# Fixed instruction orders for two units in place of one, and idle products ahead of the first scores

## What was changed

The written-out orders now reach to the end of unit 1, 32 steps in place of 16, and the first 16 are written anew. In TensorE's list the scores S0.3 of unit 1 stand behind H.13 and P.9, where they stood behind H.10 and P.6; those of unit 2 (S0.6) stand behind H.24; before, they came from the table at step 20. For the units from 3 on the tables have new starting steps. Eighteen float32 products of the identity and the mask, into a bank that nothing has used yet, stand ahead of the first scores; they wait for the operation qc.0 of VectorE, and nobody reads them. The first prep operation of a unit on ScalarE waits for qc and kc of the unit before, and the second for qs and ks, where the first used to wait for all of them. The number of products, and all else that is computed, is the same.

```diff
-PREP_START = {2: (4.0, 0.45), 3: (19.0, 0.7), 4: (32.0, 0.75), 5: (47.0, 0.95)}
-CHUNK_START = {2: (20.0, 2.4), 3: (32.5, 3.5), 4: (48.5, 3.5), 5: (65.5, 3.6)}
+FIRST_UNITS = 2
+FIRST_STEPS = FIRST_UNITS * FT
+
+PREP_START = {3: (18.5, 0.55), 4: (34.5, 0.65), 5: (48.0, 1.0), 6: (62.5, 0.9)}
+CHUNK_START = {3: (35.5, 3.0), 4: (49.5, 3.8), 5: (65.0, 3.8), 6: (81.5, 3.8)}
...
-    for u in range(2, NU):
+    for u in range(FIRST_UNITS + 1, NU):
...
 FIRST_DVE = """
-sq.0 r.0 t.0 mc.0 s.0 r.1 t.1 lscan.0 s.1 sgn.0 clamp.0 h1.0 lcarry.0 least.0 bad.0 h2.0 sq.1 pscan.0 sq.2 mc.1 sgn.1 wrap1.0 qd.0
-wrap2.0 r.2 pcarry.0 t.2 kd.0 h1.1 s.2 mc.2 lscan.1 h2.1 kc.0 sgn.2 qc.0 ks.0 pscan.1 clamp.1 qs.0 h1.2 wrap1.1 lcarry.1 least.1
...
-flag.2 sgn.3 S1.2 h1.3 h2.3 lscan.3 Y0.2 pscan.3 clamp.3 wrap1.3 add.0 lcarry.3 least.3 bad.3 hi.0 W add.1 wrap2.3 lo.0 pcarry.3
-hi.1 add.2 kd.3 lo.1 W hi.2 add.3 lo.2 qd.3 add.4 hi.3 W lo.3 kc.3 hi.4 ks.3 lo.4 qc.3 add.5 qs.3 hi.5 add.6 W hi.6 lo.5 W G0.2
...
-add.17
+sq.0 mc.0 r.0 t.0 s.0 lscan.0 sq.1 clamp.0 sgn.0 h1.0 lcarry.0 least.0 bad.0 h2.0 qd.0 pscan.0 mc.1 wrap1.0 kd.0 wrap2.0 sq.2 r.1
+pcarry.0 t.1 mc.2 lscan.1 s.1 clamp.1 qc.0 kc.0 sgn.1 ks.0 qs.0 h1.1 r.2 lcarry.1 least.1 bad.1 t.2 h2.1 s.2 pscan.1 sgn.2 wrap1.1
+qd.1 wrap2.1 kd.1 pcarry.1 lscan.2 h1.2 clamp.2 qc.1 lcarry.2 least.2 bad.2 kc.1 h2.2 S0.0 S1.0 flag.0 qd.2 ks.1 qs.1 pscan.2 kd.2
...
+W hi.1 hi.2 lo.1 qd.3 kc.3 lo.2 W qc.3 add.3 hi.3 W lo.3 add.4 W add.5 hi.4 W lo.4 W hi.5 W add.6 lo.5 ks.3 hi.6 qs.3 lo.6 add.7
...
+add.17 ks.4 add.18 hi.17 lo.17 r.5 hi.18 lo.18 add.19 hi.19 sq.5 lo.19 t.5 add.20 mc.5 hi.20 add.21 lo.20 hi.21 s.5 lscan.5 add.22
...
+hi.27 lo.27 qd.5 qc.5 add.28 hi.28 add.29 hi.29 lo.28 add.30 lo.29 add.31 hi.30 lo.30 hi.31 lo.31 add.32 hi.32 lo.32 add.33 G0.8
...
+sq_re.0 abs_re.0 sq_im.0 ln_re.0 ln_w.0 inv_re.0 sq_re.1 inv_mag.0 ln_eps.0 sq_im.1 TRIG atan.0 EXP exp_up.0 abs_re.1 exp_down.0
+ln_re.1 ln_w.1 abs_re.2 sq_re.2 ln_re.2 sq_im.2 inv_re.1 inv_mag.1 ln_w.2 ln_eps.1 abs_turn.0 TRIG cos.0 atan.1 sin.0 EXP inv_re.2
...
+ln_re.5 inv_re.5 sp1.19 sp2.19 sp3.19 sq_im.5 sq_re.5 sp1.20 sp2.20 sp3.20 ln_w.5 sp1.21 sp2.21 sp3.21 inv_mag.5 ln_eps.5 sp1.22
...
 FIRST_PE = """
-S0.0 S1.0 T0.0 T1.0 Y0.0 G0.0 S0.1 S1.1 T0.1 T1.1 Y0.1 G0.1 S0.2 S1.2 T0.2 T1.2 Y0.2 H.0 H.1 H.2 H.3 H.4 P.0 H.5 G0.2 P.1 P.2 H.6
-P.3 H.7 P.4 H.8 H.9 P.5 H.10 P.6 S0.3 P.7 S1.3 H.11 T0.3 T1.3 Y0.3 G0.3 H.12 P.8 S0.4 H.13 S1.4 P.9 T0.4 P.10 T1.4 Y0.4 H.14 P.11
-G0.4 S0.5 S1.5 P.12 Y0.5 H.15 H.16 P.13 P.14 P.15 H.17 H.18
+warm.18 S0.0 S1.0 T0.0 T1.0 Y0.0 G0.0 S0.1 S1.1 T0.1 T1.1 Y0.1 G0.1 S0.2 S1.2 T0.2 T1.2 Y0.2 G0.2 H.0 H.1 H.2 H.3 P.0 H.4 P.1 H.5 P.2 H.6
+P.3 H.7 P.4 H.8 P.5 H.9 P.6 H.10 P.7 H.11 P.8 H.12 P.9 H.13 S0.3 S1.3 T0.3 H.14 T1.3 Y0.3 G0.3 H.15 S0.4 S1.4 T0.4 P.10 T1.4 Y0.4
+P.11 G0.4 S0.5 S1.5 P.12 Y0.5 P.13 H.16 P.14 P.15 H.17 H.18 P.16 H.19 H.20 P.17 H.21 P.18 H.22 P.19 H.23 P.20 H.24 S0.6 S1.6 T0.6
+H.25 T1.6 Y0.6 G0.6 P.21 S0.7 S1.7 P.22 T0.7 T1.7 Y0.7 G0.7 H.26 S0.8 S1.8 T0.8 P.23 T1.8 Y0.8 H.27 P.24 H.28 P.25 H.29 P.26 H.30
+P.27 H.31 P.28 H.32 P.29 P.30 P.31 H.33 H.34 G0.8
 """.split()
 
 FIRST_SP = """
-W qk.0 W const v.0 v.1 v.2 W W a.1 W qc.0 qs.0 qc.1 W qs.1 general.0 v.3 qc.2 W qs.2 general.1 qk.1 W v.4 W a.2 general.2 W W W W
-W v.5 qc.3 W qs.3 qk.2 W general.3 v.6 general.4 v.7 general.5 v.8
+W qk.0 W const v.0 v.1 v.2 W W W qc.0 qs.0 a.1 qc.1 general.0 qs.1 W qc.2 v.3 W qs.2 general.1 W qk.1 v.4 W general.2 W a.2 v.5 W
+W qc.3 W W qs.3 W W qk.2 a.3 general.3 v.6 general.4 v.7 general.5 v.8 qc.4 qs.4 stores.0 qk.3 general.6 v.9 general.7 v.10
+general.8 v.11
 """.split()
...
-    return [(max(at, float(FT)), what) for at, what in times if len(what) == 3 or f"{what[0]}.{what[1] + CH - 1}" not in first]
+    return [(max(at, float(FIRST_STEPS)), what) for at, what in times if len(what) == 3 or f"{what[0]}.{what[1] + CH - 1}" not in first]
...
+                elif what == "stores":
+                    stores(int(at[0]), y1)
...
                         for before in passes_of(u - 1):
-                            act.wait_ge(prep[before], len(DVE_OPS))
+                            act.wait_ge(prep[before], max(dve_n(part, before) for part in ("qc", "kc")))
                     last = A(z, a_r, ACT.Abs)
                 elif what == "ln_re":
                     acted("abs_re")
+                    for before in passes_of(u - 1) if u > 0 else ():
+                        act.wait_ge(prep[before], max(dve_n(part, before) for part in ("qs", "ks")))
                     last = A(x, z, ACT.Ln, bias=tiny[:, 0:1])
...
+                elif what == "move":
+                    move_acc(int(at[0]))
...
-            for step in range(FT, STEPS1 + STEPS2):
+            for step in range(FIRST_STEPS, STEPS1 + STEPS2):
...
+            def warm_up(n):
+
+                pe.wait_ge(prep[0], dve_n("qc", 0))
+                for i in range(n):
+                    MM(hps[0][:, 0:P], c_ident[:, :], c_upto[:, :], start=True, stop=True)
+
             pe.wait_ge(const_loaded, 48)
             for name in FIRST_PE:
                 what, at = name.split(".")
-                if what == "H":
+                if what == "warm":
+                    warm_up(int(at))
+                elif what == "H":
...
-            for step in range(FT, STEPS1 + STEPS2):
+            for step in range(FIRST_STEPS, STEPS1 + STEPS2):
```

More of the change, by code:

```diff
@@ L142 @@
 FIRST_DVE = """
-sq.0 r.0 t.0 mc.0 s.0 r.1 t.1 lscan.0 s.1 sgn.0 clamp.0 h1.0 lcarry.0 least.0 bad.0 h2.0 sq.1 pscan.0 sq.2 mc.1 sgn.1 wrap1.0 qd.0
-wrap2.0 r.2 pcarry.0 t.2 kd.0 h1.1 s.2 mc.2 lscan.1 h2.1 kc.0 sgn.2 qc.0 ks.0 pscan.1 clamp.1 qs.0 h1.2 wrap1.1 lcarry.1 least.1
-bad.1 wrap2.1 h2.2 qd.1 pcarry.1 kd.1 lscan.2 pscan.2 clamp.2 kc.1 lcarry.2 least.2 bad.2 qc.1 W wrap1.2 S0.0 S1.0 flag.0 qs.1
-ks.1 wrap2.2 qd.2 pcarry.2 kd.2 W kc.2 Y0.0 G0.0 ks.2 qc.2 W qs.2 W S0.1 S1.1 flag.1 W r.3 sq.3 t.3 mc.3 Y0.1 s.3 G0.1 W S0.2
@@ L147 @@
-flag.2 sgn.3 S1.2 h1.3 h2.3 lscan.3 Y0.2 pscan.3 clamp.3 wrap1.3 add.0 lcarry.3 least.3 bad.3 hi.0 W add.1 wrap2.3 lo.0 pcarry.3
-hi.1 add.2 kd.3 lo.1 W hi.2 add.3 lo.2 qd.3 add.4 hi.3 W lo.3 kc.3 hi.4 ks.3 lo.4 qc.3 add.5 qs.3 hi.5 add.6 W hi.6 lo.5 W G0.2
-add.7 W lo.6 W hi.7 r.4 lo.7 sq.4 add.8 S0.3 flag.3 W S1.3 hi.8 t.4 add.9 W mc.4 lo.8 W s.4 Y0.3 add.10 hi.9 add.11 lo.9 hi.10
-lo.10 G0.3 S0.4 lscan.4 sgn.4 S1.4 hi.11 h1.4 lo.11 h2.4 add.12 Y0.4 hi.12 pscan.4 G0.4 lo.12 clamp.4 S0.5 S1.5 wrap1.4 lcarry.4
@@ L151 @@
-least.4 bad.4 wrap2.4 add.13 Y0.5 add.14 hi.13 pcarry.4 hi.14 lo.13 kd.4 lo.14 add.15 add.16 hi.15 lo.15 hi.16 lo.16 kc.4 ks.4
-add.17
+sq.0 mc.0 r.0 t.0 s.0 lscan.0 sq.1 clamp.0 sgn.0 h1.0 lcarry.0 least.0 bad.0 h2.0 qd.0 pscan.0 mc.1 wrap1.0 kd.0 wrap2.0 sq.2 r.1
+pcarry.0 t.1 mc.2 lscan.1 s.1 clamp.1 qc.0 kc.0 sgn.1 ks.0 qs.0 h1.1 r.2 lcarry.1 least.1 bad.1 t.2 h2.1 s.2 pscan.1 sgn.2 wrap1.1
+qd.1 wrap2.1 kd.1 pcarry.1 lscan.2 h1.2 clamp.2 qc.1 lcarry.2 least.2 bad.2 kc.1 h2.2 S0.0 S1.0 flag.0 qd.2 ks.1 qs.1 pscan.2 kd.2
@@ new lines @@
+wrap1.2 wrap2.2 pcarry.2 Y0.0 W qc.2 kc.2 W G0.0 qs.2 ks.2 S0.1 S1.1 flag.1 W W sq.3 r.3 mc.3 Y0.1 t.3 G0.1 s.3 S0.2 flag.2 S1.2
+lscan.3 sgn.3 clamp.3 h1.3 Y0.2 lcarry.3 least.3 bad.3 G0.2 h2.3 pscan.3 kd.3 add.0 wrap1.3 hi.0 wrap2.3 lo.0 pcarry.3 add.1 add.2
+W hi.1 hi.2 lo.1 qd.3 kc.3 lo.2 W qc.3 add.3 hi.3 W lo.3 add.4 W add.5 hi.4 W lo.4 W hi.5 W add.6 lo.5 ks.3 hi.6 qs.3 lo.6 add.7
+hi.7 sq.4 add.8 lo.7 W hi.8 r.4 lo.8 add.9 mc.4 hi.9 t.4 lo.9 add.10 s.4 add.11 hi.10 W lo.10 sgn.4 W h1.4 S0.3 flag.3 S1.3
@@ new lines @@
+lscan.4 add.12 hi.11 W W G0.3 Y0.3 h2.4 S0.4 clamp.4 lo.11 lcarry.4 least.4 bad.4 S1.4 pscan.4 hi.12 wrap1.4 lo.12 Y0.4 wrap2.4
+G0.4 kd.4 pcarry.4 S0.5 S1.5 add.13 add.14 hi.13 hi.14 lo.13 lo.14 add.15 Y0.5 kc.4 hi.15 lo.15 qd.4 qc.4 add.16 qs.4 hi.16 lo.16
+add.17 ks.4 add.18 hi.17 lo.17 r.5 hi.18 lo.18 add.19 hi.19 sq.5 lo.19 t.5 add.20 mc.5 hi.20 add.21 lo.20 hi.21 s.5 lscan.5 add.22
+clamp.5 S0.6 flag.4 sgn.5 S1.6 lcarry.5 least.5 bad.5 lo.21 h1.5 hi.22 h2.5 Y0.6 G0.6 add.23 lo.22 kd.5 S0.7 S1.7 pscan.5 wrap1.5
@@ L153 @@
+wrap2.5 pcarry.5 Y0.7 hi.23 lo.23 G0.7 add.24 hi.24 S0.8 kc.5 S1.8 ks.5 add.25 lo.24 hi.25 Y0.8 lo.25 add.26 add.27 hi.26 lo.26
+hi.27 lo.27 qd.5 qc.5 add.28 hi.28 add.29 hi.29 lo.28 add.30 lo.29 add.31 hi.30 lo.30 hi.31 lo.31 add.32 hi.32 lo.32 add.33 G0.8
 """.split()
 FIRST_ACT = """
-abs_re.0 sq_re.0 ln_re.0 sq_im.0 inv_re.0 abs_re.1 ln_w.0 ln_re.1 inv_re.1 inv_mag.0 ln_eps.0 TRIG atan.0 sq_re.2 sq_re.1 sq_im.2
-atan.1 sq_im.1 abs_re.2 EXP ln_w.1 ln_re.2 exp_up.0 ln_w.2 inv_re.2 exp_down.0 inv_mag.1 ln_eps.1 abs_turn.0 TRIG cos.0 atan.2 W
@@ L158 @@
[L158 to L161, removed]
@@ L162 @@
-sq_re.4 sp1.8 sq_im.4 sp2.8 sp3.8 W sp1.9 sp2.9 ln_w.4 sp3.9 W T0.3 sp1.10 T1.3 sp2.10 W sp3.10 sp1.11 sp2.11 Y0.3 sp3.11
-inv_mag.4 sp1.12 ln_eps.4 sp2.12 TRIG atan.4 EXP sp3.12 sp1.13 T0.4 Y0.4 sp2.13 sp3.13 sp1.14 T1.4 sp2.14 sp3.14 exp_up.4
```

(23 more changed lines are left out.)

## The computation

```
B, H, S, D = 4, 8, 768, 48           # float32 throughout
a_re_n, a_im_n = (a_re * scale, a_im * scale)   # scale = min(mag, 0.999) / (mag + 1e-6)
for t in range(S):                   # S_re, S_im: D x D per batch and head
    S_re, S_im = ar * S_re - ai * S_im + einsum('bhd,bhe->bhde', k[t], v[t]), ar * S_im + ai * S_re
    y[t] = einsum('bhd,bhde->bhe', q[t], S_re)
x = y.transpose(0, 2, 1, 3).reshape(3072, 384)
h = x @ w_in                          # 384 x 2048
x = (max(h, 0) + log1p(exp(-abs(h)))) @ w_out
h = x @ w2_in
out = where(h > 0, h, exp(min(h, 0)) - 1) @ w2_out
```

## The kernel as it stood

| | |
|---|---|
| median of 3 runs | 1027.68 us |
| profiled execution, its own time | 1028.85 us |
| its span | 1027.1 us |
| TensorE products / weight loads, busy | 954.8 us (93%) / 866.9 us (84%) |
| VectorE, ScalarE, GpSimd busy | 636.3 us (62%), 561.8 us (55%), 37.3 us (4%) |
| share of the chain that ended last | PE 75%, DMA 8%, DVE 5%, ACT 4%, issue 4% |
| first product of TensorE | 35.66 us after the start |

### Its profile

The page is one execution under the profiler, slowest core; times in us unless marked ns, Lnnn a source line. Parts: engine busy times, 40 slices in busy tenths (PEclk is TensorE's granted clock), DMA queues, the critical chain, the costliest instruction groups (busy, mean ns, idle before and its releaser), DMA issues.

```text
span 1027.1 us, 16241 instructions
## 1 busy us (share of the span) xinstructions
PE 954.8 (93%) x6304; PEld 866.9 (84%) x6304; DVE 636.3 (62%) x1084; ACT 561.8 (55%) x897; POOL 37.3 (4%) x76
## 2 busy tenths in 40 slices
PE   0589797998999999999999999999999999999998
PEld 0478796997999999989999999888888888888886
DVE  6888697876968778688644576544434454454443
ACT  8668567567578677686543575334233243243322
POOL 0301001000010010010100000000000000000000
PEclk9859899898999999999999999999999999999999
DMA  6755617337265073190440352001001010010000
GB/s 197 183 187 92 128 66 93 125 55 127 66 78 150 11 103 126 31 151 11 56 81 2 101 169 67 19 0 62 1 20 43 1 62 1 0 62 1 31 1 32
DMA packets 35683, 71.69 MB, mean 70 GB/s; under 512 B 4208, under 2 KB 20720, under 8 KB 35568
## 3 DMA queue, kind: packets, MB, share of 16 engines
q1 hardware_dynamic: 32304, 60.90, 23.1%
q0 software_dynamic: 3264, 9.44, 6.8%
HBM read 42.01 MB, written 9.44 MB: 50 GB/s over the span
## 4 chain that ended last, share of the span: by engine, by line
PE 75%; DMA 8%; DVE 5%; ACT 4%; issue 4%; SPq 1%; POOL 1%; ACTq 0%; DVEq 0%; POOLq 0%
PE acc L1130 11%; PE hps L1110 11%; PE acc L1132 11%; PE acc L1131 11%; PE hps L1112 11%; PE hps L1111 11%; DMA kT<-kq 5%; PE aps L1061 4%; PE aps L1090 3%; PE aps L1083 2%; DMA qT<-t_a 2%; ACT L656 1%; POOL kT L628 1%; PE aps L1065 1%; DMA sides<-sides_dram 1%
## 5 line engine op out<-in xcount | busy, mean ns | idle before, releaser
L760 ACT ACTIVATE sp<-hps 128x512 f32<-128x512 f32 x96 | 57.5, 599 | 221.9 <-PE hps L1112 221.9
L970 DVE SCALAR_TENSOR_TENSOR sp<-hps,sp 128x384 f32<-128x384 f32 (+1 forms) x224 | 136.3, 608 | 51.7 <-ACT sp L753 42.6
L981 DVE TENSOR_SCALAR gh<-sp 128x512 fp32r<-128x512 f32 x96 | 41.0, 427 | 202.3 <-PE acc L1132 202.3
L1130 PE MATMUL acc<-gh,wb_h 128*128 128x384 f32 x384 | 135.9, 354 | 2.9 <-DVE gl L988 2.5
L1132 PE MATMUL acc<-gh,wb_l 128*128 128x384 f32 x384 | 130.1, 339 | 0.0
L1131 PE MATMUL acc<-gl,wb_h 128*128 128x384 f32 x384 | 130.0, 339 | 0.0
L1130 PE MATMUL acc<-gh,wa_h 128*128 128x512 f32 x288 | 112.0, 389 | 0.0
L1131 PE MATMUL acc<-gl,wa_h 128*128 128x512 f32 x288 | 112.0, 389 | 0.0
L1132 PE MATMUL acc<-gh,wa_l 128*128 128x512 f32 x288 | 112.0, 389 | 0.0
L1061 PE MATMUL aps<-qT,kT 96*128 96x128 f32 x384 | 60.0, 310 | 55.7 <-DMA qT<-qq 35.7
L1061 PEld LDWEIGHTS aps<-qT,kT 96*128 96x128 f32 x384 | 57.2, 222 | 57.8 <-issue 57.5
(11 more groups left out here) (131 smaller groups left out, 2029.0 us busy)
## 6 DMA issues: line engine op xcount, KB each, us to landing
stage<-w_in_dram SPq DMA_DIRECT2D x16, 384.0 KB, 3.9
stage<-w_out_dram SPq DMA_DIRECT2D x16, 384.0 KB, 3.4
vs<-v_in_dram SPq DMA_DIRECT2D x24, 224.0 KB, 2.8
qq<-qT_in_dram SPq DMA_DIRECT2D x8, 576.0 KB, 4.2
kq<-kT_in_dram SPq DMA_DIRECT2D x8, 576.0 KB, 6.2
y<-y_sb SPq DMA_DIRECT2D x24, 192.0 KB, 5.9
x_in<-y SPq DMA_DIRECT2D x6, 768.0 KB, 5.2
out_dram<-y_sb SPq DMA_DIRECT2D x18, 256.0 KB, 2.3
```

Of the source, the lines that this page charges most:

```text
L970: V.scalar_tensor_tensor(whole, hps[g % 3][:, 0:width(u)], 0.0, whole, ALU.max, ALU.add).then_inc(g_sum, 1)
L1130: MM(ps, w_h[:, f, d, :], gh[:, g % 2, 0:n], start=f == 0, stop=False)
```

## Measured

Run time went down by 1.8%.

The changed kernel takes 1009.25 us, the median of 4 runs (1006.76 to 1010.2), against 1027.82 us for the kernel before on the same chip; the ratio is 0.9815, with a 95% interval of 0.9801 to 0.9829. That is 18.6 us less. The profiled execution has a span of 1005.0 us. TensorE's products are busy 948.9 us of it, so its time without a product fell from 72.3 us (1027.1 - 954.8) to 56.1 us, and 5.9 us came off its busy time. But the idle products count as busy.

What follows compares the result with a forecast made beforehand. The prediction took TensorE to bound the kernel; 13 us from waits, 4 from the clock and 2 from the start, less 3 for unit 5, gave 16 us of gain: 1012 us, range 1000 to 1024 us.

Steps and rivals of the forecast that it cites:

- the largest term: At the first scores of units 1 to 3, 13 of 18.5 us of TensorE's waits were taken as gone.
- TensorE bounds the kernel, and a gain must come from its gaps and its slow clock: From 700 to 800 us TensorE is busy without a gap at full clock; gains come from gaps and earlier slow clock.
- Three more steps of the network ahead of unit 1's scores fill TensorE's wait for the transfers: Three steps of 18 products each, some 9 us at full clock, cover unit 1's wait of 6.15 us behind a transfer.
- the last prep operations slip by a step: With the new order, the last prep operations move later by about one step while the added network steps cover the wait.
- The start is worth 2 us: At the kernel's start, idle products and the shorter row of operations ahead of qc.0 together gain 2 us.
- The 18.5 us of waits: Up to 300 us, TensorE's waits of 11.9 and 6.6 us for qT and kT, placed at units 1 to 3's first scores.
- 4 us come back from the clock: After gaps the clock is low, 0.72 around unit 1's gap; without three such gaps TensorE regains some 4 us.
- 3 us are given back because unit 5 has less time: In the new tables unit 5 has less time between its prep and its scores, costing 3 us.

## Looking back

### Why the forecast came out near the time, and which of its steps failed

The forecast was 1012 us, the time is 1009.25 us: 16 us of gain against 18.6 us. The number came out near by luck: the largest term rests on a step that does not work as it was described, the other terms are mis-sized or stand in the wrong place, and their errors cancel.

- **TensorE bounds the kernel, and a gain must come from its gaps and its slow clock:** this held. Its time without a product of the computation fell by 9.1 us (72.3 to 63.2 us) and its busy time, without the idle products, by 13.0 us (954.8 to 941.8 us).
- **Three more steps of the network ahead of unit 1's scores fill TensorE's wait for the transfers, and the waits at the first scores of units 1 to 3 go for 13 of 18.5 us (the largest term):** this step failed as a mechanism. With that place alone the kernel took 1038.63 us, 1.1% slower than before; on top of the new start it took 1035.52 us. The step took the wait of 6.15 us in the chain for one of TensorE alone. But the filling steps need ScalarE, and ScalarE waits for the same transfers, because the squares of unit 2 are written over the tiles that are being sent; softplus stands behind those squares in ScalarE's list, and VectorE waits for softplus. A piece of weights that the steps need was late as well, since its load stands behind the transfer of qs: with the place alone ScalarE waited 3.2 us for qc's transfer and 4.2 us for these weights, and TensorE 18.2 us for VectorE's results, against 4.2 us before. The trace of the kernel before gave a hint: from 100 to 114 us VectorE was busy only 9.32 of 14 us (14.00 after), and 3.0 us of the rest it waited for ScalarE.
- **What makes the main part of the gain:** unit 1's kc and qc are worked out and sent some 11 us earlier, together with the later place of the scores. (kc, qc, ks and qs are the four results of a unit's prep that DMAs bring to TensorE's layout.) The forecast said that the last prep operations slip by a step; that is so for ks and qs, but kc and qc moved ahead. With all the new orders of the first 16 steps the kernel took 1008.4 us; with only kc and qc worked out and sent late again (91.9 us for kc, as in the kernel before, instead of 80.7 us) it took 1021.18 us, and ScalarE's wait for kc's transfer grew from 0.8 to 12.7 us. Those 12.8 us are the largest effect that was isolated. The early transfers are needed but were not seen to be enough: with the new start and the new order of unit 1's prep, and the scores at their old place, the kernel took 1023.16 us, against 1024.05 us with the new start alone, although qc's transfer landed 5.7 us earlier. In that run qs went out 4.8 us later, so how much is owed to the place of the scores stays open.
- **The start is worth 2 us:** too small. The new order up to the end of unit 0's attention alone brought 4.9 us (1024.05 us), with the first scores 4.5 us earlier in the changed kernel. It was ahead by 7.3 us when it came to unit 1's scores, and the wait there grew from 6.3 to 8.9 us: a lead ahead of a wait for a transfer is partly spent in it. The idle products are no part of it that shows: without them the changed kernel took 1011.33 us (ratio 0.9838, 0.9814 to 0.9862, against 0.9815, 0.9801 to 0.9829), and alone on the kernel before they gave 0.9987 (0.9971 to 1.0004).
- **The 18.5 us of waits:** 1.8 us of them stood in unit 0 (at 46.1 us), so units 1 to 3 had 16.7 us. Gone are the 6.3 us at unit 1's and the 5.6 us at unit 2's first scores (TensorE is busy 11.68 of 12 us from 176 to 188 us, 8.17 before). Unit 3's are not: 4.8 us became 5.0 us (busy 4.33 of 8 us from 226 us, clock 0.57). And 6.1 us of new waits for `prob` came in (0.2 to 6.3 us). With the old places of units 2 and 3, behind the new first 16 steps, the kernel took 1008.4 us, no more than the changed one: of the 4.9 us that the written orders of steps 16 to 31 were ahead by 200 us, 1.9 us were left in the end.
- **4 us come back from the clock:** these runs do not settle the size. In the profiled pair the busy time of the real products fell by 13.0 us, at a mean granted clock of 0.975 before and 0.985 after. But the clock differs from one execution to the next and the time hardly follows it: 13 executions of the kernel before had 0.973 to 0.987, and the four at 0.973 to 0.975 took 1027.69 to 1030.72 us, the four at 0.985 to 0.987 took 1027.18 to 1029.14 us. The changed kernel had 0.977 to 0.985.
- **3 us are given back because unit 5 has less time:** the place was right, the wait another, and little of it stayed. The lead fell from 23.0 to 18.5 us between steps 64 and 69, around unit 5's first scores, and was 22.1 us in the end; between 345 and 366 us the chain of the changed kernel runs

```profile
351.01 9.60 DMA kT<-t_c
360.60 0.02 issue
360.63 0.04 ACT t_c L706
...
361.70 0.47 ACT y_sb L787
...
362.30 0.41 PE acc L1149
```

so ScalarE waits again for a transfer out of a tile that it is about to overwrite, and the copy of `acc` that TensorE needs stands behind it. It is the mechanism of unit 1 once more.

An instruction that has all it needs stands behind one that waits: with kc and qc sent late, the softplus of a finished step stood behind the 12.7 us wait of a square. The page "PSUM — Partial Sum Buffer" of the Trainium skill, in the section "Engine vs sequencer instructions", states that the queues of ScalarE and VectorE are strict FIFO. The trace agrees with that rule: that softplus started at 103.2 us, after the square of 100.3 us, though its input was there at 87.6 us.

### What to carry to other kernels

Before a gap of one engine is filled with other work, look whether the engines that feed this work stand still in the same stretch: if they wait for the same transfer, to write over its source, the filler waits with them. Then start the transfer earlier as well; a buffer of its own for the source would be another way, which was not tried. And of a change that moves everything at once, put back one transfer or one stretch at a time: here 16 of 32 rewritten steps carried all of the gain that could be measured.

### What the runs showed of the hardware

The idle products brought the slow stretch of TensorE forward and did not remove it. Before, the clock was 1.00 (2.4 GHz) from 36 to 44 us and 0.53 from 44 to 76 us; with the products alone added it was 0.50 (1.2 GHz) from 36 to 44 us and 0.61 after. In the changed kernel without them it was 1.00 and 0.95, with them 0.50 and 0.86, each from one profiled execution. Over the whole execution the mean granted clock of the timed runs was 0.967 to 0.975 with the products alone added and 0.973 to 0.987 for the kernel before beside them; of the changed kernel, 0.977 to 0.985 with them and 0.986 to 0.994 without. Yet the timed runs show no difference for either pair (1027.79 against 1028.97 us, 1009.25 against 1011.33 us). A likely reason, which no run tests, is that VectorE is busy 27 to 29 of these 32 us.
